# Weaving the scan of a linear-attention kernel with its other VectorE work, and moving sums, an inverse and the logits to other engines

## The chip, the cores and the metric

The kernel runs on one core of a Trainium2 chip. The metric is the time of one execution on the device in microseconds (us); three runs of the kernel before are shown, and one further execution was profiled. The core has a matrix engine (TensorE, PE in the rows; PEld is its weight load), VectorE (DVE), ScalarE (ACT), GpSimd (POOL) and the engine that issues transfers (SP). Each engine works through its own instruction list in order; semaphores join the lists.

## The reference: linear attention with a complex decay, then two mixtures of experts

```python
def _attn_ref(q, k, v, a_re, a_im):                 # batch 4, 8 heads, 768 tokens, 48 channels
    mag = np.sqrt(a_re * a_re + a_im * a_im)
    scale = np.minimum(mag, 0.999) / (mag + 1e-06)
    a_re_n, a_im_n = (a_re * scale, a_im * scale)
    for t in range(S):
        new_re = ar * S_re - ai * S_im
        new_im = ar * S_im + ai * S_re
        kv = np.einsum('bhd,bhe->bhde', k[:, :, t], v[:, :, t])
        S_re, S_im = (new_re + kv, new_im)
        y[:, :, t] = np.einsum('bhd,bhde->bhe', q[:, :, t], S_re)
```

The result is laid out as 3072 token rows of 384 numbers. A first mixture of 8 experts (384 to 1024 to 384, every expert for every token, weighted by a balanced softmax of `x @ w_gate`) follows, and then a second one in which each token goes to its best expert alone. Only the attention and the logits `x @ w_gate` are touched here.

## The kernel before, in words

**Units.** The attention stage works in 24 units: 4 batches of 6 chunks of 128 tokens, all 8 heads together. With c the chunk's number in its batch, a unit with c = 0 has no state to read, and one with c = 5 passes none on; these units are shorter. The decays of a batch are made by a prefix product (the scan) over 64 positions, outwards from the middle of every chunk, for all chunks of the batch at once.

**The scan.** It is split into 6 pieces of 11 steps (the last has 9). A step is three VectorE instructions, each pair joined by a dependence: a product of 192 columns (L286), then a difference and a sum of 48 columns (L288, L289), then the next step's product. A `Chain` puts a wait behind each of them. Each piece is preceded by `normalise`, five instructions that limit the magnitude (L274 to L279), whose input ScalarE makes with Square, Sqrt, Ln and Exp (`square`, `magnitude`). GpSimd adds the two squares between them (L236). The pieces of batch 0 run before the first unit. After that, each unit u carries one piece, number u + 7, so the last pieces are done in unit 16; units 17 to 23 carry none.

**A unit.** ScalarE copies the decays of a unit into place and squares them (`place_decays`, `squares`; L421 to L431). GpSimd adds real and imaginary squares (L243); VectorE inverts them (L311, 512 columns), multiplies q or k by the inverse (L319) and then by the decay for the left side (L182 on VectorE), while GpSimd does the right side (L182 on GpSimd). TensorE then turns k (L539, 4 + 4 transposes), computes the scores of the even heads (L524), alternates products for the state with scores of the odd heads (L529, L524), finishes the state products (L529), and, once VectorE has masked the scores (L327), computes y (L573, L577). ScalarE copies y; TensorE turns it to x (L587); ScalarE and VectorE make two parts of x, high and low (L480, L380). The logits come from nine small matmuls with the gate weights as the loaded operand (L510), are copied, and turned back (L515). VectorE updates the state (L339 to L348), which ScalarE spreads for the next unit (L489).

**Order.** The order on each engine is written out by hand. TensorE in unit u: k turns, even scores, odd scores with state products, y(u), logits(u-1), x turns(u), turn of the logits(u-1). VectorE in unit u: inverse for u+1, masks, scaling of u+1, state, six scan steps, low part of x, five scan steps, `normalise` of the next piece. ScalarE ends a unit with `magnitude`, `place_decays(u+2)` and `squares(u+2)`. The DMA queue of SP loads decays, q, k and v some units ahead; q and k of a buffer wait for both scaled halves (`half_by_dve`, `half_by_pool`).

In batch 0 ScalarE runs `magnitude(p)` and then `square(p + 2)` for each piece p, and `square(p + 2)` waits until `normalise(p)` is done, because both use the same two buffers (`p % 2`).

After the attention stage comes the dense mixture, which keeps TensorE busy, and then the routed one.

Of the kernel before, what the change touches and what calls it, by code (L numbers as in the profile page):

```python
# [109 lines left out]
def attention(nc, mem, banks, ident, causal, qk_in, v_in, a_in, w_gate, gate, first_half, weights_in):  # L110
# [15 lines left out]
    rcp = mem.at("inverse_square", [PT, 2, 2, PAIRS * MID], F32, mem.after)  # L126
# [14 lines left out]
    sc_a, sc_b, kt_re, kt_im, yb, kvb, xtb, ltb = banks  # L141
# [4 lines left out]
    wg, wg_hi, wg_lo, ltr = mem.gate_w  # L146
    lt_bank, lg_bank = ltb[0:E, 0:CH], ltb[:, CH:2 * CH]
# [7 lines left out]
    with ExitStack() as ctx:  # L155
# [8 lines left out]
        pre_part, pre_placed, sq_ready, sum_ready, inverted, div_ready, half_by_dve, half_by_pool = map(  # L164
            sem, ("unit_decay_part", "unit_decay_placed", "squares_ready", "sum_of_squares_ready", "inverted", "div_ready", "half_by_dve",
                  "half_by_pool"))
# [5 lines left out]
        gate_w_in, gate_w_hi, gate_w_split, lt_done, lt_placed, lg_done, lg_placed, weights_hi = map(  # L172
            sem, ("gate_w_in", "gate_w_hi", "gate_w_split", "logits_t_done", "logits_t_placed", "logits_done", "logits_placed",
                  "first_weights_hi"))
        block = ctx.enter_context(nc.Block())

        def scaled(engine, u, side):
            wide_of = lambda ap: ap.unsqueeze(2).to_broadcast([PT, 2, 2, PAIRS, MID])
            cols = slice(side * MID, side * MID + MID)
            source = qkn[:, u % 2, side, :, :].rearrange("p w (g i) -> p w g i", g=PAIRS)  # L180
            decay = pre[:, u % 2, side, :, :, :].unsqueeze(1).to_broadcast([PT, 2, 2, PAIRS, MID])
            return engine.tensor_tensor(qk[:, u % 2, :, :, :, cols], wide_of(source), decay, ALU.mult)  # L182

        @block.sync
        def _(sp):
# [10 lines left out]
            def rows(u):  # L196
                if u >= 2:
                    sp.wait_ge(half_by_dve, u - 1)
                    sp.wait_ge(half_by_pool, u - 1)
                sp.dma_start(qkn[:, u % 2, :, :, :].rearrange("p s w x -> p (s w x)"), qk_in[u, :, :]).then_inc(  # L200
                    qk_landed[u % 2], 16)
# [23 lines left out]
        def _(pool):  # L225
            nc.gpsimd.memset(eps[:, :], EPS).then_inc(eps_set, 1)
            nc.gpsimd.memset(ltr[:, :], 0.0)
# [4 lines left out]

            def add_squares_of_a(p):
                pool.wait_ge(squared, 2 * p + 2)
                n = span(p).stop - span(p).start
                nc.gpsimd.tensor_tensor(mags[:, p % 2, 0:n, :], mags[:, p % 2, 0:n, :], scls[:, p % 2, 0:n, :],  # L236
                                        ALU.add).then_inc(mag2_ready, 1)

            def add_squares(u):
                pool.wait_ge(sq_ready, u + 1)  # L240
                if u >= 2:
                    pool.wait_ge(half_by_dve, u - 1)
                nc.gpsimd.tensor_tensor(rcp[:, u % 2, :, :], sq[:, :, RE, :], sq[:, :, IM, :], ALU.add).then_inc(sum_ready, 1)  # L243

            def scale_right(u):
                pool.wait_ge(div_ready, u + 1)
                scaled(nc.gpsimd, u, RIGHT).then_inc(half_by_pool, 1)

            for p in range(NCH + 1):
                add_squares_of_a(p)  # L250
            add_squares(0)
            add_squares_of_a(NCH + 1)
            scale_right(0)
            add_squares(1)
            for u in range(UNITS):
                if u + 1 < UNITS:
                    scale_right(u + 1)
                if u + NCH + 2 < UNITS:
                    add_squares_of_a(u + NCH + 2)
                if u + 2 < UNITS:  # L260
                    add_squares(u + 2)

        @block.vector
        def _(dve):
# [3 lines left out]
            newton, step, chunk, state_step = (Chain(dve, s) for s in (newton_steps, scan_steps, w_steps, state_steps))  # L268

            def normalise(p):  # L270
                n = span(p).stop - span(p).start
                m, r, t = mags[:, p % 2, 0:n, :], scls[:, p % 2, 0:n, :], tmp[:, 0:n, :]
                dve.wait_ge(mag_ready, p + 1)
                newton(nc.vector.scalar_tensor_tensor(out=t, in0=m, scalar=EPS, in1=r, op0=ALU.add, op1=ALU.mult))  # L274
                newton(nc.vector.scalar_tensor_tensor(out=r, in0=t, scalar=-2.0, in1=r, op0=ALU.add, op1=ALU.mult))
                newton(nc.vector.scalar_tensor_tensor(out=m, in0=m, scalar=0.999, in1=r, op0=ALU.min, op1=ALU.mult))
                for t in range(2):
                    a = flat[:, p // NCH % 2, span(p), t, :]
                    last = nc.vector.scalar_tensor_tensor(out=a, in0=a, scalar=-1.0, in1=m, op0=ALU.mult, op1=ALU.mult)  # L279
                last.then_inc(normal_ready, 1)  # L280

            def scan(p, lo, hi):
                r = p // NCH % 2
                for j in range(max(span(p).start + lo, 1), min(span(p).start + hi, span(p).stop)):
                    last, here = flat[:, r, j - 1, :, :], flat[:, r, j, :, :]
                    step(nc.vector.tensor_tensor(prod[:, :, :, :], last.unsqueeze(1).to_broadcast([PT, 2, 2, LANES]),  # L286
                                                 here.unsqueeze(2).to_broadcast([PT, 2, 2, LANES]), ALU.mult))
                    nc.vector.tensor_tensor(here[:, RE, :], prod[:, 0, RE, :], prod[:, 1, IM, :], ALU.subtract)  # L288
                    step(nc.vector.tensor_tensor(here[:, IM, :], prod[:, 0, IM, :], prod[:, 1, RE, :], ALU.add))  # L289
                    if j == MID - 1:  # L290
                        dve.sem_inc(scanned, 1)

            def scan_first(p, lo, hi):
                if lo == 0:
                    dve.wait_ge(normal_ready, p + 1)
                scan(p, lo, hi)
# [16 lines left out]
            def scale(u):  # L313
                dve.wait_ge(inverted, u + 1)
                dve.wait_ge(qk_landed[u % 2], 16 * (u // 2 + 1))
                if u >= 2:
                    dve.wait_ge(y_done, u - 1)
                halves = qkn[:, u % 2, :, :, :].rearrange("p s w x -> p (s w) x")[:, 0:4:3, :]
                nc.vector.tensor_tensor(halves, halves, rcp[:, u % 2, :, :], ALU.mult).then_inc(div_ready, 1)  # L319
                dve.wait_ge(div_ready, u + 1)  # L320
                scaled(nc.vector, u, LEFT).then_inc(half_by_dve, 1)
# [10 lines left out]
            def update_state(u):  # L332
                b, c = divmod(u, NCH)
                dve.wait_ge(kv_done, kept(u) + 1)
# [10 lines left out]
                if not c:  # L345
                    dve.sem_inc(state_read, 1)
# [42 lines left out]
        def _(act):  # L389
# [68 lines left out]
            for u in range(UNITS):  # L458
# [7 lines left out]
                if p < UNITS:  # L466
                    square(p)
# [999 lines left out]
```

## Time and profile before

| | us |
|---|---|
| median of three runs | 2685.68 (2677.63 to 2690.08) |
| the profiled execution | 2684.36 |
| its span, first to last instruction | 2682.6 |

```profile
PE 2405.5 (90%) x13954; PEld 2332.6 (87%) x13955; DVE 1260.8 (47%) x2461; ACT 722.5 (27%) x1269; POOL 338.3 (13%) x249
PE   0386777889999999999999999999999999589998
DVE  7898888844444333333333333333333332465533
POOL 1222222221110110110110110110110100022221
PEclk9966655566999999999999999999999999699999
```

The first line gives the busy time of each engine over the whole span. In the others every digit is the busy share of one fortieth of the span (67 us) in tenths, and PEclk is the clock granted to TensorE, in tenths of full speed. The attention stage is the first ten digits. After it TensorE is busy throughout at full clock. Full speed is 2.4 GHz; the only other level in the records is half of it, 1.2 GHz.

### The profile page before, as it was taken

Reading aid. Unit: us, or ns where it says so; the run is one execution under the profiler, and the core shown is the slowest. Engines: PE = TensorE matmul, PEld = TensorE weight load, DVE = VectorE, ACT = ScalarE, POOL = GpSimd, SP = SyncE. Lnnn points to the kernel's source line nnn. Section 1 sums busy time; section 2 is a strip of 40 time slices with the busy share of each in tenths; the row PEclk is TensorE's granted clock in tenths of the full one; section 3 lists DMA queues with packets and bytes.
Section 4 is the critical chain, followed back from the end, with each engine's and each line's share of the span. In section 5 each row is a group of like instructions: output and inputs, shape, how many; then the busy total and the mean of one; then the engine's idle time right before and its main releaser. Section 6 shows DMA issues by size and latency. Waiting matters only on the chain. (4 is left out here: it accounts for less than half of the span.)

```text
span 2682.6 us, 40896 instructions
## 1 busy us (share of the span) xinstructions
PE 2405.5 (90%) x13954; PEld 2332.6 (87%) x13955; DVE 1260.8 (47%) x2461; ACT 722.5 (27%) x1269; POOL 338.3 (13%) x249
## 2 busy tenths in 40 slices
PE   0386777889999999999999999999999999589998
PEld 0376766778999999999999999999999999578897
DVE  7898888844444333333333333333333332465533
ACT  4535445332221121121111111211211212154322
POOL 1222222221110110110110110110110100022221
PEclk9966655566999999999999999999999999699999
DMA  3101111000100000000000000000000001243210
GB/s 119 35 29 65 48 47 56 33 33 12 48 24 0 24 24 0 24 23 0 23 23 0 23 23 0 23 23 0 23 23 0 24 24 54 97 141 125 85 41 21
DMA packets 44716, 96.79 MB, mean 36 GB/s; under 512 B 4101, under 2 KB 26651, under 8 KB 44640
## 3 DMA queue, kind: packets, MB, share of 16 engines
q1 hardware_dynamic: 40672, 84.97, 9.2%
q0 software_dynamic: 3968, 10.82, 1.2%
q8 instruction: 46, 0.75, 0.1%
q14 instruction: 30, 0.25, 0.0%
HBM read 161.83 MB, written 10.81 MB: 64 GB/s over the span
## 5 line engine op out<-in xcount | busy, mean ns | idle before, releaser
L875 PE MATMUL bank<-x_parts,w_hi 128*128 (+1 forms) x3072 | 782.8, 335 | 0.1
L760 ACT ACTIVATE h_hi<-bank 128x384 fp32r<-128x384 f32 x512 | 250.2, 492 | 1249.4 <-PE bank L875 1249.3
L829 DVE SCALAR_TENSOR_TENSOR h_lo<-bank,h_hi 128x384 fp32r<-128x384 f32 x512 | 284.0, 557 | 576.4 <-ACT h_hi L760 576.4
L875 PEld LDWEIGHTS bank<-x_parts,w_hi 128*128 128x128 f32 x3072 | 553.7, 188 | 0.2 <-DVEq L797 0.2
L875 PE MATMUL bank<-x_parts,w_lo 128*128 (+1 forms) x1536 | 513.5, 334 | 0.0
L887 PE MATMUL bank<-w_hi,h_hi 128*128 128x384 f32 x1536 | 513.3, 334 | 0.0
L887 PE MATMUL bank<-w_hi,h_lo 128*128 128x384 f32 x1536 | 513.1, 334 | 0.0
L887 PE MATMUL bank<-w_lo,h_hi 128*128 128x384 f32 x1536 | 513.0, 334 | 0.0
L849 DVE SCALAR_TENSOR_TENSOR mixed<-bank,gate,mixed 128x384 f32 (+1 forms) x336 | 207.5, 618 | 442.5 <-PE bank L887 442.5
L875 PEld LDWEIGHTS bank<-x_parts,w_lo 128*128 128x128 f32 x1536 | 288.7, 188 | 0.0
L887 PEld LDWEIGHTS bank<-w_lo,h_hi 128*128 128x128 f32 x1536 | 288.3, 188 | 0.0
L887 PEld LDWEIGHTS bank<-w_hi,h_hi 128*128 128x128 f32 x1536 | 288.3, 188 | 0.0
L887 PEld LDWEIGHTS bank<-w_hi,h_lo 128*128 128x128 f32 x1536 | 288.3, 188 | 0.0
L736 POOL TENSOR_TENSOR w_lo<-w_raw,w_hi 128x1536 fp32r<-128x1536 f32 x30 | 104.6, 3509 | 1340.6 <-ACT w_hi L750 1340.6
L524 PE MATMUL bank<-scaled_q_k 64*128 64x128 f32 x768 | 165.2, 379 | 0.0
L529 PEld LDWEIGHTS bank<-v_rows,scaled_k_rows 128*64 128x64 f32 x640 | 57.5, 211 | 108.8 <-issue 108.1
L529 PE MATMUL bank<-v_rows,scaled_k_rows 128*64 128x48 f32 x640 | 72.6, 313 | 88.0 <-issue 88.0
L524 PEld LDWEIGHTS bank<-scaled_q_k 64*128 64x128 f32 x768 | 137.1, 267 | 12.9 <-issue 5.9
L1356 PE MATMUL bank<-routed_w,routed_h 128*128 x744 | 136.9, 340 | 4.4 <-DVE routed_h L1325 1.6
L1369 PE MATMUL bank<-routed_w,routed_xt 128*128 x558 | 138.4, 402 | 1.5 <-DVE routed_xt L1299 1.3
L1356 PEld LDWEIGHTS bank<-routed_w,routed_h 128*128 128x128 f32 x744 | 127.8, 188 | 6.1 <-issue 6.0
L1369 PEld LDWEIGHTS bank<-routed_w,routed_xt 128*128 128x128 f32 x558 | 104.9, 192 | 23.5 <-issue 2.3
(197 smaller groups left out, 2292.2 us busy)
## 6 DMA issues: line engine op xcount, KB each, us to landing
routed_w_raw<-in_moe_w SPq DMA_DIRECT2D x64, 1536.0 KB, 7.8
w_raw<-in_moe_w SPq DMA_DIRECT2D x32, 768.0 KB, 6.0
q_k<-in_qk SPq DMA_DIRECT2D x24, 512.0 KB, 3.9
decay<-in_a SPq DMA_DIRECT2D x20, 528.0 KB, 5.4
v_rows<-in_v SPq DMA_DIRECT2D x24, 192.0 KB, 2.4
mixed_rows<-mixed SPq DMA_DIRECT2D x4, 1152.0 KB, 4.6
decay<-in_a SPq DMA_DIRECT2D x4, 432.0 KB, 4.6
routed_x<-mixed_rows,gather_now POOLq DMA_INDIRECT x31, 3.1
```

The source lines that it names most:

```text
L524: done = nc.tensor.matmul(by_side[h % 2][:, h // 2, :], qk[own(h), par, K, part, h // 2, :], qk[own(h), par, Q, part, h // 2, :], start=pa ...
L529: return nc.tensor.matmul(kv[own(h), part, h // 2, :], krow[:, part, h // 2, own(h)], vn[:, u % 3, h, :], start=True, stop=True)
L736: last = nc.gpsimd.tensor_tensor(parts[par][1][:, :, :], raw[:, :, :], parts[par][0][:, :, :].bitcast(F32), ALU.subtract)
L760: nc.scalar.activation(h_parts[par][0][:, c, :], h_bank[c], ACT.Relu).then_inc(h_hi, 1)
L829: nc.vector.scalar_tensor_tensor(out=h_parts[par][1][:, c, :], in0=h_bank[c], scalar=0.0, in1=h_parts[par][0][:, c, :].bitcast(F32), op0=A ...
L849: nc.vector.scalar_tensor_tensor(out=row, in0=y_bank[s], scalar=g, in1=row, op0=ALU.mult, op1=ALU.add).then_inc(y_added, 1)
L875: last = nc.tensor.matmul(h_bank[c].rearrange("p (u s) -> p u s", u=SUB), w1_parts[half][w][:, k, c * PT:(c + 1) * PT], mem.x[:, bass.ds(b ...
L887: last = nc.tensor.matmul(y_bank[s], h_parts[par][a][:, f, s * PT:(s + 1) * PT], w2_parts[half][w][:, f, :], start=m == 0, stop=m == len(t ...
L1356: last = nc.tensor.matmul(y_bank, hT[:, a, f, :], w2p[:, bass.ds(side, 1), b, f, :].rearrange("p s d -> p (s d)"), start=n == 0, stop=n == ...
L1369: last = nc.tensor.matmul(h_bank[g], xT[:, par, a, k, :], w1p[:, bass.ds(side, 1), b, k, g * BANK:(g + 1) * BANK].rearrange("p s f -> p (s ...
```

## The change

Names that tell what moves where:

- VectorE: each scan step is cut into `product(p, k)` and `sums(p, k)`, and nearly every gap between them holds another instruction of the unit (masks, inverse, scaling, state, `normalise`). The waits are placed ahead of the instruction that needs them and no longer behind the one that makes the value.
- The addition of the squares of a (`add_squares_of_a`) and the scaling of the right side move from GpSimd to VectorE. GpSimd keeps only the memsets at the start.
- The sum of squares of a unit is made on TensorE: two matmuls with the identity, 512 columns each, into a PSUM bank (`sum_squares`).
- The reciprocal is replaced by Ln and Exp on ScalarE (`guess_inverse`) and one Newton step of two VectorE instructions (`invert`).
- The logits have x as the loaded operand and the gate weights (8 columns) as the moving one, so that they come out in token rows; the copy and turn of the logits go away.
- On TensorE `logits(u-2)` and `turn_x(u-1)` move into the middle of unit u. On ScalarE the copy of y and the spreading of the state stand behind `magnitude`.
- In batch 0, `normalise(p + 1)` is woven into steps 2 to 6 of piece p, and the addition of squares p + 2 follows at step 7.

```diff
-            def invert(u):
-                dve.wait_ge(sum_ready, u + 1)
-                nc.vector.reciprocal(rcp[:, u % 2, :, :], rcp[:, u % 2, :, :]).then_inc(inverted, 1)
+            def invert(u, n):
...
+                if n == 0:
+                    dve.wait_ge(guess_ready, u + 1)
+                    nc.vector.tensor_tensor(trial[:, :, :], square_sums.rearrange("p (s x) -> p s x", s=2), rcp[:, :, :], ALU.mult).then_inc(inverted, 1)
+                else:
+                    dve.wait_ge(inverted, 2 * u + 1)
+                    nc.vector.scalar_tensor_tensor(out=rcp[:, :, :], in0=trial[:, :, :], scalar=-2.0, in1=rcp[:, :, :],
+                                                   op0=ALU.add, op1=ALU.mult).then_inc(inverted, 1)
...
+            for p in range(NCH):
+                product(p, 0)
+                sums(p, 0)
+                product(p, 1)
+                sums(p, 1)
+                product(p, 2)
+                normalise(p + 1, 0)
+                sums(p, 2)
+                product(p, 3)
+                normalise(p + 1, 1)
+                sums(p, 3)
...
+            for u in range(UNITS):
+                a, p = u + 1, u + NCH + 1
+                product(p, 0)
+                sums(p, 0)
+                product(p, 1)
+                mask(u, 0)
+                sums(p, 1)
+                mask(u, 1)
+                product(p, 2)
+                invert(a, 0)
+                sums(p, 2)
+                invert(a, 1)
+                product(p, 3)
                 if p + 1 < UNITS:
-                    normalise(p + 1)
+                    add_squares_of_a(p + 1)
+                sums(p, 3)
+                divide(a)
+                product(p, 4)
+                add_state(u)
+                sums(p, 4)
+                scale(a, LEFT)
+                product(p, 5)
+                decay_state(u, RE)
+                sums(p, 5)
+                decay_state(u, IM)
+                product(p, 6)
+                scale(a, RIGHT)
+                sums(p, 6)
+                new_state(u)
+                product(p, 7)
+                if u:
+                    x_low(u - 1)
+                sums(p, 7)
+                normalise(p + 1, 0)
...
+            def guess_inverse(u):
+                act.wait_ge(summed, u + 1)
+                if u:
+                    act.wait_ge(div_ready, u)
+                flat_rcp = rcp[:, :, :].rearrange("p s x -> p (s x)")
+                nc.scalar.activation(flat_rcp, square_sums, ACT.Ln).then_inc(log_ready, 1)
+                act.wait_ge(log_ready, u + 1)
+                nc.scalar.activation(flat_rcp, flat_rcp, ACT.Exp, scale=-1.0).then_inc(guess_ready, 1)
...
+            def sum_squares(u):
+                pe.wait_ge(sq_ready, u + 1)
+                if u:
+                    pe.wait_ge(inverted, 2 * u - 1)
+                for part in (RE, IM):
+                    last = nc.tensor.matmul(square_sums, ident[:, :], sq[:, :, part, :], start=part == RE, stop=part == IM)
+                last.then_inc(summed, 1)
...
                 for h in range(0, H, 2):
                     last = score(h)
                 last.then_inc(scored, 1)
+                if u + 1 < UNITS:
+                    sum_squares(u + 1)
+                if u >= 2:
+                    pe.wait_ge(y_copied, u)
+                    logits(u - 2)
...
+                if u:
+                    turn_x(u - 1)
                 if c:
                     pe.wait_ge(wide_ready, kept(u))
```

## Rows read from the trace of the kernel before

**Rows 1.** Busy time by stretch (us); columns: PE, PEld, DVE, ACT, POOL, granted clock, DMA.

```profile
402.00:469.00 67.00, 51.02 (x284) 45.83 (x284) 58.90 (x133) 34.92 (x55) 15.34 (x8) 0.58 0.17 56
```

**Rows 2.** Timeline, TensorE: start, duration (us), line, operation, records, idle before.

```profile
101.22 1.94 PE L539 MATMUL bank<-ident,scaled_q_k 128*128 128x128 f32 x8 [101.22 <-POOL scaled_q_k L182]
103.09 3.78 PE L524 MATMUL bank<-scaled_q_k 64*128 64x128 f32 x16
106.80 0.45 PE L529 MATMUL bank<-v_rows,scaled_k_rows 128*64 128x48 f32 x2
...
112.90 1.94 PE L529 MATMUL bank<-v_rows,scaled_k_rows 128*64 128x48 f32 x24
...
166.12 1.94 PE L529 MATMUL bank<-v_rows,scaled_k_rows 128*64 128x48 f32 x24
167.99 1.17 PE L573 MATMUL bank<-wide_state,scaled_q_k 128*128 128x96 f32 x4
...
174.84 0.32 PE L510 MATMUL bank<-x_parts,w_gate_hi 128*8 128x128 f32 x1
...
176.66 1.92 PE L539 MATMUL bank<-ident,scaled_q_k 128*128 128x128 f32 x8
...
556.16 1.91 PE L539 MATMUL bank<-ident,scaled_q_k 128*128 128x128 f32 x8
...
656.82 6.51 PE L524 MATMUL bank<-scaled_q_k 64*128 64x128 f32 x32
```

**Rows 3.** The same view: odd scores and state products in a stretch at 2.4 GHz.

```profile
621.20 0.29 PE L529 MATMUL bank<-v_rows,scaled_k_rows 128*64 128x48 f32 x2 [2.01 <-issue]
...
622.05 0.32 PE L529 MATMUL bank<-v_rows,scaled_k_rows 128*64 128x48 f32 x2
```

**Rows 4.** Busy time by stretch, two of 3 us in unit 22.

```profile
636.00:639.00 3.00, 3.00 (x23) 2.83 (x22) 0.56 (x1) 2.70 (x6) 0.00 (x0) 0.83 0.00 0
639.00:642.00 3.00, 0.99 (x9) 0.77 (x9) 0.00 (x0) 2.92 (x6) 0.85 (x1) 1.00 0.00 0
```

**Rows 5.** Timeline, VectorE, in unit 9.

```profile
345.41 0.69 DVE L327 SCALAR_TENSOR_TENSOR scores<-bank,causal 128x512 f32<-128x512 f32 x1 [1.24 <-PE bank L524]
346.02 0.68 DVE L319 TENSOR_TENSOR q_k<-q_k,inverse_square 128x512 f32<-128x512 f32 x1
346.74 1.22 DVE L182 TENSOR_TENSOR scaled_q_k<-q_k,unit_decay 128x1024 f32<-128x1024 f32 x1
...
352.00 0.36 DVE L347 TENSOR_TENSOR state<-state_by_re,state_by_im 128x192 f32<-128x192 f32 x1
352.27 0.35 DVE L348 TENSOR_TENSOR state<-state_by_re,state_by_im 128x192 f32<-128x192 f32 x1
...
352.77 0.36 DVE L286 TENSOR_TENSOR step_products<-decay 128x192 f32<-128x192 f32 x1
353.16 0.21 DVE L288 TENSOR_TENSOR decay<-step_products 128x48 f32<-128x48 f32 x1
...
353.52 0.36 DVE L286 TENSOR_TENSOR step_products<-decay 128x192 f32<-128x192 f32 x1
```

**Rows 6.** The instructions of line 344: count, min/median/max ns, first and last start.

```profile
L344 DVE TENSOR_TENSOR state_by_im<-state_sum,chunk_decay x16: 545/1550/1656, 145.7 to 651.4; 128x384 f32<-128x384 f32 x16
```

**Rows 7.** Timeline, ScalarE, at the end of a unit.

```profile
356.32 1.05 ACT L489 ACTIVATE wide_state<-state 64x384 f32<-64x384 f32 x2
...
361.71 1.06 ACT L421 ACTIVATE unit_decay<-decay 128x504 f32<-128x504 f32 x1
...
364.89 1.07 ACT L465 ACTIVATE scaled_k_rows<-bank 128x512 f32<-128x512 f32 x2
```

**Rows 8.** The same view, before the first unit.

```profile
18.45 0.64 ACT L398 ACTIVATE magnitude<-decay 128x528 f32<-128x528 f32 x1 [3.68 <-DVE decay L279]
...
23.67 0.64 ACT L408 ACTIVATE scale<-scale 128x528 f32<-128x528 f32 x1
```

**Rows 9.** Timeline, VectorE, before the first unit: the first step of piece 0.

```profile
18.39 0.36 DVE L286 TENSOR_TENSOR step_products<-decay 128x192 f32<-128x192 f32 x1
```

More of the change, by code:

```diff
@@ L267, in _, with add_squares_of_a @@
                                     ALU.subtract).then_inc(gate_w_split, 1)
-            newton, step, chunk, state_step = (Chain(dve, s) for s in (newton_steps, scan_steps, w_steps, state_steps))
-            def normalise(p):
+            newton, step, chunk, state_step, invert_step = (
+                Chain(dve, s) for s in (newton_steps, scan_steps, w_steps, state_steps, inverted))
+            def add_squares_of_a(p):
+                dve.wait_ge(squared, 2 * p + 2)
                 n = span(p).stop - span(p).start
[L272 to L280, printed above, removed]
@@ L282, in scan @@
-            def scan(p, lo, hi):
-                r = p // NCH % 2
-                for j in range(max(span(p).start + lo, 1), min(span(p).start + hi, span(p).stop)):
-                    last, here = flat[:, r, j - 1, :, :], flat[:, r, j, :, :]
-                    step(nc.vector.tensor_tensor(prod[:, :, :, :], last.unsqueeze(1).to_broadcast([PT, 2, 2, LANES]),
-                                                 here.unsqueeze(2).to_broadcast([PT, 2, 2, LANES]), ALU.mult))
+                nc.vector.tensor_tensor(mags[:, p % 2, 0:n, :], mags[:, p % 2, 0:n, :], scls[:, p % 2, 0:n, :],
+                                        ALU.add).then_inc(mag2_ready, 1)
@@ new lines, in _ @@
+            add_squares_of_a(0)
+            add_squares_of_a(1)
+            for n in range(5):
+                normalise(0, n)
+            for p in range(NCH):
[10 more added lines that the diff above has]
+                product(p, 4)
+                normalise(p + 1, 2)
+                sums(p, 4)
+                product(p, 5)
+                normalise(p + 1, 3)
+                sums(p, 5)
+                product(p, 6)
+                normalise(p + 1, 4)
+                sums(p, 6)
+                product(p, 7)
+                if p + 2 < NCH + 2:
+                    add_squares_of_a(p + 2)
+                for k in range(7, STEPS):
+                    sums(p, k)
+                    product(p, k + 1) if k + 1 < STEPS else None
@@ L388, in _ @@
+            x_low(UNITS - 1)
         @block.scalar
@@ L500, in _, with turn_x @@
         def _(pe):
+            def turn_x(u):
+                pe.wait_ge(y_copied, u + 1)
+                if u:
+                    pe.wait_ge(xhi_placed, u)
+                    pe.wait_ge(xlo_placed, u)
+                for kc in range(KC):
+                    last = nc.tensor.transpose(xt[:, kc, :], yrow[:, kc * PT:(kc + 1) * PT], ident[:, :])
+                last.then_inc(x_back, 1)
             def logits(u):
```

331 lines of the change are left out of this document (177 added, 154 removed).

## The prediction

> **What bounds the kernel now.** The page's slices show the attention stage in the first ten fortieths and TensorE full at 2.4 GHz behind it, so only a later or earlier end of that stage moves the total. Write S for the time at which TensorE begins a unit. The stage starts at S(0) = 101.2, reaches S(18) = 556.2 and S(23) = 656.8 [rows 2]. In the busy time by stretch VectorE works 58.9 of 67 us, TensorE 51.0 at a mean clock of 0.58 [rows 1]: up to unit 17 VectorE sets the pace. From S(18) on it has no scan left and TensorE sets it: 100.7 us for five units.
>
> TensorE alone, at 1.2 GHz, start to start [rows 2]: k turns 1.87 (101.22 to 103.09), even scores 3.71 (to 106.80), odd scores with state products 6.10 (to 112.90), last state products 1.87 (166.12 to 167.99), y 6.85 (to 174.84), logits with the turns of x and logits 1.82 (to 176.66). Sum 22.2, in a unit of 26.6. So VectorE hides at most 4 us behind which TensorE lies.
>
> **The clock.** A mean of 0.58 [rows 1] says that 2.4 GHz holds for (0.58 - 0.5)/0.5 = 16% of the time, 4.3 us of a 26.6 us unit. It comes after logits, x turns and k turns have run back to back, and much of it is spent over an idle engine: in 639 to 642 the clock is 1.00 and TensorE busy for 0.99 of 3 us [rows 4]. Back-to-back work alone does not bring it: the 32 half-height scores of unit 23 take 6.5 us, 0.203 each, with nothing between, still at 1.2 GHz [rows 2]. At 2.4 GHz two groups of odd scores and state products take (622.05 - 621.20) = 0.85 for one [rows 3], against 6.10/4 = 1.52: a factor of 1.8, less than 2.
>
> **VectorE.** Removed per unit: the inverse and GpSimd's share of the port. Line 344 takes 1.55 us in the median and 0.545 at its shortest [rows 6], the latter when GpSimd is idle; I take 0.55 for it and its twin L343. Weaving: an independent instruction starts 0.09 before the end of the one ahead (0.27 against 0.36), a dependent one 0.03 behind it (0.39 against 0.36) [rows 5]. A step is 0.75 (352.77 to 353.52) and becomes 0.27 + 0.26 = 0.53 where both gaps are filled. New costs start to start: 512 columns 0.61 (345.41 to 346.02), right scaling 1.14 (as the left, 1.22 less overlap), squares of a 0.62. Unit sum: 11 steps 5.8, masks 1.2, Newton step 1.2, divide 0.6, scalings 2.3, squares 0.6, state 2.0, low part of x 0.5, `normalise` 3.2: 17.4, instead of about 26. VectorE is no longer the bound by its busy time.
>
> The Trainium skill, page "VectorE: DVE Perf Modes", section "The DRAIN you can't avoid", says the next instruction does not start until the pipe is empty, whatever the waits. Rows 5 disagree with it for independent instructions (0.27 against 0.36); by the rule a step would stay at 0.75, the third rival below.
>
> **What is late next: a loop through three engines.** S(u+1) waits for the right scaling of u+1. That stands on VectorE behind mask 1 of unit u, which waits for the odd scores, which on TensorE now stand behind the new sums of squares and the logits.
>
> On VectorE, from mask 1: mask 0.61, half the Newton step twice 1.2, squares of a 0.62, divide 0.6, state sum 0.46, left 1.14, two decays 0.92, right 1.23, five products 5 x 0.27 and four sums 4 x 0.26: 9.2, with the odd dependence and two handovers 9.8. Before, the scaled halves came some 5 us after mask 1 and nobody waited.
>
> On TensorE, at 1.2 GHz: k turns and even scores 5.58. Sum of squares: a 128-column fp32 matmul is two records of 0.203 to 0.231 [rows 2]; two matmuls of 512 columns are 16 such, 3.25 to 3.7 us, at 2.4 GHz half; I take 3.4. They need ScalarE's squares of u+1: state 0.8 behind the right scaling, copy of y 0.5, spreading 1.05, decays and squares 3.2 (361.71 to 364.89) [rows 7], so they start at S + 5.8, just behind the scores. Logits: nine weight loads, 1.0. Then 6.1. Odd scores end at 5.8 + 3.4 + 1.0 + 6.1 = 16.3. The loop is 16.3 + 9.8 = 26.1 at 1.2 GHz: no gain. TensorE's own sum is 22.2 + 3.4 - 0.2 = 25.4.
>
> So the gain depends on the clock. The logits and x turns leave the k turns, which ends today's rise; in their place stand 3.4 us of full-height streaming, behind which the clock should rise, now over work that is waited for. I take a high stretch of 3.4 us (now 4.3) in four units of five. It saves 0.5 on the logits and 2.2 on the odd scores (2.9 us of stretch at factor 1.75): 2.7. Loop 26.1 - 0.8 x 2.7 = 24.0.
>
> Units with c = 5 have no k turns and state products, but the squares of the next batch wait for the scan's last step and start at S + 7.0: 7.0 + 3.4 + 1.0 + 3.3 + 0.1 and 8.2 on VectorE = 22.9, with the clock 21.6 (now 24.2); unit 17, without scan, 19.
>
> **Before the first unit.** Now a piece costs 12.8 (11 steps of 0.75, 3.6 for `normalise`, 1.0 behind GpSimd). Woven it would be 11.4 on VectorE. But `normalise(p+1)` now comes at step 2 of piece p, and its input is made by ScalarE only after `normalise(p)`: from 18.45 to 24.31 [rows 8]. VectorE reaches it at 18.4 + 1.1 = 19.5 [rows 9] and stalls 4.8. Then the cycle is: five weaves 0.63 + 4 x 1.27 = 5.7, ScalarE 6.0: 11.7 per piece. the first (for piece 1) at 24.4, the sixth (for piece 6, in piece 5) at 24.4 + 5 x 11.7 = 83; with 5.7 and two steps the scan ends at 90.7 (now 88.0). Then decays and squares of unit 0 3.2, sum on TensorE 3.4, squares of unit 1 1.1 (ahead of the guess in ScalarE's list), Ln and Exp 1.5, Newton 1.4, divide 0.7, scalings 2.4: S(0) = 104.6, 3.4 later than now.
>
> **The sum, on the profiled execution.** S(18) = 104.6 + 15 x 24.0 + 2 x 21.6 + 19 = 526.8 (now 556.2). Units 18 to 22: VectorE's part of the loop is 6.5 without the scan, so TensorE's sum binds, 25.4 less 2.7 = 22.7, unit 18 (no state read) 20.8: with one low unit 112 (now 100.7). S(23) = 638.8 against 656.8: 18.0 earlier; the end of unit 23 has one copy and turn less, 0.3. 2684.4 - 18.3 = 2666.1. The profiled execution lies 1.3 below the median, so 2667. Costed at nothing: Ln and Exp (ready at S + 11, wanted at S + 14; were TensorE faster by 3 us, they would be on the path), `magnitude` (needed at S + 27, ready at S + 24), DMA issues (they wait for the same events as before), x's two parts.
>
> **The rivals.**
> - *The clock stays at 1.2 GHz* (slower). Units have 4096 + 2048 columns of full height broken by half-height scores and the eight-column logits, and the existing rise is taken apart; if none comes, the loop is 26.1, c = 5 22.9, the tail 22.8 + 4 x 25.5. S(18) = 104.6 + 391.5 + 45.8 + 19.6 = 561.5, S(23) = 686.3, 29.5 later: 2715. It turns to slower once fewer than one unit in two sees the rise (29.5 against 47.5 us between no unit and four in five). For it: the 6.5 us of unit 23 at 1.2 GHz [rows 2]. Against: full-height work did raise it.
> - *The clock stays high from the sums of squares to the end of y.* Loop 22.5 (all odd scores at 2.4 GHz), c = 5 19.5, unit 17 16.5; TensorE then no longer binds the tail, 19.5 a unit. S(18) = 104.6 + 337.5 + 55.5 = 497.6, S(23) = 595: 2623. For it: TensorE would have hardly a gap. Against: y does not hold the clock up now. The Trainium skill, "TensorE: Matmul & The Clock Gate", Part 1, says that activity releases the throttle; a TensorE that hardly rests would give this rival, yet rows 2 and 4 show busy stretches at half clock.
> - *The weave hides nothing.* Nine gaps of 0.12 in the path from mask 1 come back, loop + 1.1: 15 x 1.1 = 17, so 2684, no change. For it: the 0.75 a step. Against: rows 5.
>
> **How the numbers follow.** Chances: forecast 0.45, clock low 0.15, clock high 0.2, weave without effect 0.2. The range takes in most of the two clock cases: 2625 to 2705. About 0.5%, 13 us, is what can be told from no change. Faster by more than that (below 2672): three quarters of the forecast's case 0.33, the high clock 0.2, a little of the third 0.02: 0.55. Slower (above 2699): low clock 0.14, 0.04 from the others: 0.18. Same: 0.27.
>
> **What would show it.** Right: S(0) near 104.6 with a first wait of VectorE of nearly 5 us in front of the second `normalise`; L343 and L344 at 0.55; VectorE waiting for the odd scores in every unit; units of 23 to 26 us by clock; the last five units slower than now. Wrong: S(0) before 98; a unit under 22 while the clock is low; VectorE above 80% busy; the sums of squares far from 3.4 us at 1.2 GHz; ScalarE's squares late by more than 1 us.

## The result, and the profile after

The changed kernel takes 2677.04 us (median of 20 runs, 2669.35 to 2681.53), the kernel before in runs beside it 2685.40 (20 runs, 2674.86 to 2690.08). The ratio is 0.9968 with a 95% interval of 0.9959 to 0.9976: 8.4 us faster, where 19 were forecast. The profiled execution took 2671.95 us, 5.1 below its own median; its last instruction comes 2669.9 after its first.

The page of the profile after: busy time per engine, then tenths per fortieth of the span.

```profile
PE 2485.4 (93%) x14026; PEld 2368.0 (89%) x14027; DVE 1155.6 (43%) x2533; ACT 747.7 (28%) x1293; POOL 188.1 (7%) x176
PE   0498999999999999999999999999999999589998
DVE  6876767533444333333333333333333332475533
POOL 0000000000110110110110110110110100022221
PEclk9965555565999999999999999999999999699999
```

GpSimd is gone from the first ten digits. VectorE has 105 us less to do over the span, TensorE 80 us more, and three of the clock digits of the attention stage are 5 where they were 6.

Busy time by stretch after: the stretch of [rows 1], then units 18 to 22, then unit 23.

```profile
402.00:469.00 67.00, 63.86 (x316) 53.58 (x314) 51.10 (x154) 38.54 (x60) 0.00 (x0) 0.56 0.15 48
526.00:642.00 116.00, 113.32 (x583) 95.65 (x581) 41.56 (x65) 37.07 (x64) 0.00 (x0) 0.59 0.08 26
642.00:667.00 25.00, 22.58 (x100) 21.05 (x99) 4.89 (x7) 4.90 (x10) 0.00 (x0) 0.50 0.01 1
```

TensorE is busy for 63.9 of 67 us (51.0 before), VectorE for 51.1 (58.9 before): they have changed places. In the last units TensorE rests for 2.7 of 116 us, so its sum alone counts there.

The starts of the units S(u), read from the first matmul of each: S(0) 104.3, S(18) 525.5, S(23) 642.2, and the dense mixture begins at 667.75. Before: 101.2, 556.2, 656.8 [rows 2] and 678.57. From unit 2 on, units with a scan take 23.7 to 24.0 us (about 26.6 before, but 22.2 where c = 0, so those two got 1.5 longer), units 5 and 11 with c = 5 take 24.0 (24.2), units 18 to 22 together 116.7 (100.7), unit 23 up to the dense mixture 25.6 (21.8). So 30.7 us were won up to S(18), 16.1 given back in the five units behind it and 3.8 in the last: the attention stage ends 10.8 earlier.

The timeline of TensorE after, unit 10 (start, duration, line, operation, records, idle before).

```profile
338.66 1.93 PE L649 MATMUL bank<-ident,scaled_q_k 128*128 128x128 f32 x8
...
344.23 3.78 PE L624 MATMUL bank<-squares,ident 128*128 128x512 f32 x4
347.02 0.99 PE L616 MATMUL bank<-w_gate_hi,x_parts 128*128 128x8 f32 x1
...
348.86 0.32 PE L640 MATMUL bank<-v_rows,scaled_k_rows 128*64 128x48 f32 x2
349.10 0.71 PE L635 MATMUL bank<-scaled_q_k 64*128 64x128 f32 x4
...
351.99 1.22 PE L635 MATMUL bank<-scaled_q_k 64*128 64x128 f32 x4
353.14 1.94 PE L640 MATMUL bank<-v_rows,scaled_k_rows 128*64 128x48 f32 x24
```

And VectorE from the second mask on, up to the start of the next unit at 362.5.

```profile
353.25 0.69 DVE L340 SCALAR_TENSOR_TENSOR scores<-bank,causal 128x512 f32<-128x512 f32 x1 [6.75 <-PE bank L635]
353.86 0.35 DVE L271 TENSOR_TENSOR step_products<-decay 128x192 f32<-128x192 f32 x1
354.12 0.68 DVE L308 TENSOR_TENSOR inverse_trial<-bank,inverse_square 128x512 f32<-128x512 f32 x1
...
358.26 1.22 DVE L333 TENSOR_TENSOR scaled_q_k<-q_k,unit_decay 128x1024 f32<-128x1024 f32 x1
359.66 0.55 DVE L362 TENSOR_TENSOR state_by_re<-state_sum,chunk_decay 128x384 f32<-128x384 f32 x1
...
361.11 1.21 DVE L333 TENSOR_TENSOR scaled_q_k<-q_k,unit_decay 128x1024 f32<-128x1024 f32 x1
```

The forecast loop is there: the odd scores end 14.6 us after S (338.66 to 353.25), VectorE has waited 6.75 us for them, and the next unit starts 9.3 us later, when the right scaling (361.11) is done. The four odd scores from 349.10 on take 0.71 a group, those at 351.99 take 1.22: the 2.4 GHz stretch covers three of four groups. "Loaded" are here the 15 units up to unit 16 whose c is not 5. Eleven of them have exactly one such stretch, 3.4 us long (347.9 to 351.3 here), which starts 8.4 to 9.7 us behind S; units 3 and 4 have a second, units 0 and 1 one of 10.2. Unit 17 (c = 5) has one as well, units 5 and 11 have none.

That the loop, and not TensorE's sum alone, sets the pace shows where c = 0 and TensorE has less to do. Unit 6 takes 23.7 too, and TensorE then waits 3.1 us for the right scaling. In a c = 5 unit it waits for the squares instead (unit 11).

```profile
267.35 1.97 PE L649 MATMUL bank<-ident,scaled_q_k 128*128 128x128 f32 x8 [3.14 <-DVE scaled_q_k L333]
```

```profile
369.24 3.78 PE L624 MATMUL bank<-squares,ident 128*128 128x512 f32 x4 [2.92 <-ACT squares L523]
```

The nine logits matmuls at 1.2 GHz, in unit 23, and those behind the last y.

```profile
645.88 0.37 PE L616 MATMUL bank<-w_gate_hi,x_parts 128*128 128x8 f32 x1
646.12 0.35 PE L616 MATMUL bank<-w_gate_lo,x_parts 128*128 128x8 f32 x1
...
647.89 1.01 PE L635 MATMUL bank<-scaled_q_k 64*128 64x128 f32 x3
```

```profile
660.72 0.35 PE L616 MATMUL bank<-w_gate_hi,x_parts 128*128 128x8 f32 x1
...
663.13 0.35 PE L616 MATMUL bank<-w_gate_hi,x_parts 128*128 128x8 f32 x1 [0.36 <-ACT gate L537]
...
667.75 1.01 PE L982 MATMUL bank<-x_parts,w_hi 128*128 128x384 f32 x2
```

From 645.88 to 647.89 nine of them take 2.0 us, 0.22 each, twice the 1.0 that the forecast gave them.

Before the first unit, VectorE meets the stall that was forecast.

```profile
24.67 0.71 DVE L245 SCALAR_TENSOR_TENSOR newton<-magnitude,scale 128x528 f32<-128x528 f32 x1 [4.84 <-ACT scale L501]
...
36.35 0.71 DVE L245 SCALAR_TENSOR_TENSOR newton<-magnitude,scale 128x528 f32<-128x528 f32 x1 [0.26 <-ACT scale L501]
```

### The profile page after: what moved, and what is told of

Same layout as the page of the kernel before. It is cut to its first block and busy times, and to the rows that moved or that the text cites. A ratio compares the mean times of both kernels' runs of the same rounds, so it can differ in the third digit from the quotient of the medians.

```text
span 2669.9 us, 41004 instructions
## 1 busy us (share of the span) xinstructions
PE 2485.4 (93%) x14026; PEld 2368.0 (89%) x14027; DVE 1155.6 (43%) x2533; ACT 747.7 (28%) x1293; POOL 188.1 (7%) x176
## 5 line engine op out<-in xcount | busy, mean ns | idle before, releaser
L843 POOL TENSOR_TENSOR w_lo<-w_raw,w_hi 128x1536 fp32r<-128x1536 f32 x30 | 104.6, 3510 | 1977.4 <-ACT w_hi L857 1977.4
L624 PE MATMUL bank<-squares,ident 128*128 128x512 f32 x96 | 86.7, 1057 | 106.2 <-ACT squares L523 106.2
L635 PE MATMUL bank<-scaled_q_k 64*128 64x128 f32 x768 | 171.2, 386 | 0.0
L635 PEld LDWEIGHTS bank<-scaled_q_k 64*128 64x128 f32 x768 | 144.4, 277 | 12.1 <-issue 6.4
L624 PEld LDWEIGHTS bank<-squares,ident 128*128 128x128 f32 x96 | 27.7, 318 | 135.4 <-ACT squares L523 109.6
```

The costliest lines, as they stand in the source:

```text
L624: last = nc.tensor.matmul(square_sums, ident[:, :], sq[:, :, part, :], start=part == RE, stop=part == IM)
L635: done = nc.tensor.matmul(by_side[h % 2][:, h // 2, :], qk[own(h), par, K, part, h // 2, :], qk[own(h), par, Q, part, h // 2, :], start=pa ...
L843: last = nc.gpsimd.tensor_tensor(parts[par][1][:, :, :], raw[:, :, :], parts[par][0][:, :, :].bitcast(F32), ALU.subtract)
```

## The experiments

Each is the changed kernel with one edit; e7 and e9 join several. Ratios are to the kernel before, run beside it, with the 95% interval; the changed kernel itself stands at 0.9968.

| edit | median us | ratio |
|---|---|---|
| e1 sums of squares on VectorE | 2625.25 | 0.9762 (0.9749 to 0.9774) |
| e3 logits as before | 2647.48 | 0.9848 (0.9823 to 0.9872) |
| e7 both | 2633.26 | 0.9802 (0.9789 to 0.9814) |
| e10 three logits matmuls of nine | 2646.44 | 0.9852 (0.9831 to 0.9873) |
| e2 reciprocal on VectorE | 2729.56 | 1.0173 (1.0157 to 1.0188) |
| e5 right scaling on GpSimd | 2711.60 | 1.0098 (1.0083 to 1.0114) |
| e6 no steps between mask and scaling | 2676.08 | 0.9966 (0.9953 to 0.9980) |
| e4 later `normalise` before the first unit | 2672.51 | 0.9948 (0.9935 to 0.9961) |
| e9 e1 and e4, scalings first | 2603.97 | 0.9706 (0.9689 to 0.9723) |

**e1: the sums of squares.** TensorE's two matmuls are taken out and VectorE adds the squares ahead of its first mask.

```diff
+            def add_squares(u):
+                dve.wait_ge(sq_ready, u + 1)
+                nc.vector.tensor_tensor(both[:, :, :], sq[:, :, RE, :], sq[:, :, IM, :], ALU.add).then_inc(summed, 1)
-            def sum_squares(u):
```

> The changed kernel, but each unit's sum of squares is one VectorE addition of 512 columns again placed ahead of mask 0, and not two matmuls with the identity. Theory: TensorE is full in nearly every unit (63.9 of 67 us), so its own sum decides; the two matmuls cost 3.4 us at 1.2 GHz, but they bring the one stretch at 2.4 GHz of each unit, worth 2.7 us. Without them the stretch goes: units of 23.0 (now 23.8), the units with c = 5, which have no stretch now, 17.8 (now 24.0), start of unit 0 some 3 us earlier: 2640 us, ratio to the kernel before 0.983. Rival: the matmuls cost their full time and the clock is the same without them: units of 20.4, 2590 us, 0.964. Second rival: the matmuls are hidden (the loop over VectorE sets the unit): 2675, 0.996.

Measured: 2625.25 us, between the two. Most loaded units take 22.9 and c = 5 units about 17, near the theory's 23.0 and 17.8; units 18 to 22 take 20.3 each, less than expected. Busy time by stretch and TensorE's timeline of e1:

```profile
402.00:469.00 67.00, 64.29 (x343) 58.39 (x344) 51.92 (x156) 36.95 (x57) 0.00 (x0) 0.55 0.12 40
```

```profile
407.54 1.94 PE L648 MATMUL bank<-ident,scaled_q_k 128*128 128x128 f32 x8
...
415.13 0.45 PE L639 MATMUL bank<-v_rows,scaled_k_rows 128*64 128x48 f32 x2
...
424.92 0.65 PE L687 MATMUL bank<-wide_state,scaled_q_k 128*128 128x96 f32 x4
```

The odd scores begin at S + 7.6 instead of S + 10.2, all of them now at 1.2 GHz. A rise comes behind the turns of x, over y (0.65 a group at 424.92), and in few units: a loaded unit costs TensorE's plain sum, 25.4 + 1.0 - 3.4 = 23.0. So in loaded units the rise that came with the squares had given back most of their price (0.9 a unit is won without them, 14 us). In units 5 and 11, where it never came, they cost 7 each: 3.5 for the matmuls and 3 for the wait in front of them. Behind S(18) they cost 3 each. The dense mixture starts 47.4 earlier: 1.9 by S(0), 14.2 in the 15 loaded units, 16.3 in the two c = 5 units and unit 17, 15.0 in units 18 to 22. The edit brings 52 us by the medians and 43 between the two profiled executions.

**e3: the logits as they were.** x is the moving operand again, with the copy and turn of the result.

```diff
-                    last = nc.tensor.matmul(lg_bank, x[:, kc, :], w[:, kc, :], start=n == 0, stop=n == len(terms) - 1)
+                    last = nc.tensor.matmul(lt_bank, w[:, kc, :], x[:, kc, :], start=n == 0, stop=n == len(terms) - 1)
```

> The changed kernel with the logits in their earlier form (gate weights loaded, x moving, the 8 x 128 result copied by ScalarE and turned back), at the place in the order where the change has them. Theory: the nine loads of x take 0.21 us each at 1.2 GHz against 0.11 for the moving form, so the new form costs 1.0 us more per unit where the clock is low, 0.5 where it is high, and some 3 us in the last unit: 2660 us, ratio 0.990. Rival: the form doesn't matter, or the added copy and turn cost as much as they save: 2677, 0.997.

Measured: 2647.48 us, but six runs spread from 2636.38 to 2663.78, and the profiled one is the slowest. TensorE's timeline of it:

```profile
413.44 0.31 PE L628 MATMUL bank<-x_parts,w_gate_lo 128*8 128x128 f32 x1
413.55 0.41 PE L628 MATMUL bank<-x_parts,w_gate_hi 128*8 128x128 f32 x2
413.76 0.31 PE L628 MATMUL bank<-x_parts,w_gate_lo 128*8 128x128 f32 x1
...
421.68 1.14 PE L708 MATMUL bank<-wide_state,scaled_q_k 128*128 128x96 f32 x4 [0.69 <-issue]
```

One matmul takes 0.11 us here (413.44, 413.55, two more to 413.76), half of the new form. Even so most loaded units of this execution take 24.4, longer than 23.8: the turn of the logits (0.2) is back, and there is a new gap of 0.7 in front of y. It comes from the edit's order on ScalarE: y waits for the copy of the logits, which stands behind the copy of x (e7 has the same order, and its trace names the wait). The old form in a better order was not tried. Unit 23 up to the dense mixture falls to 20.5 from 25.6, but its first 6.3 us and the second half of unit 22 run at 2.4 GHz (623.3 to 640.4), so that is not the price of the logits alone. C = 5 units fall to about 20, unit 5 with a rise of 10.2 us. The other five runs lie 5 to 27 us lower, at mean clocks of 0.911 to 0.932 against 0.909; where their rises fell this trace can't show.

**e7: both.**

```diff
+                nc.vector.tensor_tensor(both[:, :, :], sq[:, :, RE, :], sq[:, :, IM, :], ALU.add).then_inc(summed, 1)
+                    last = nc.tensor.matmul(lt_bank, w[:, kc, :], x[:, kc, :], start=n == 0, stop=n == len(terms) - 1)
```

> Both edits together: sum of squares as a VectorE addition, logits in the earlier form. Theory: TensorE's sum at 1.2 GHz is then 22.0 us a unit, as before the change; units of 22.0 to 22.3, c = 5 near 17: 2620 us, ratio 0.976. Rival: the loop over VectorE now binds at 23 and more: 2640, 0.983.

Measured: 2633.26 us, 8 us slower than e1 alone, with cheaper logits on TensorE. The stretch of [rows 1] in e7, and the wait of y in unit 23, where the engine ahead is named:

```profile
402.00:469.00 67.00, 65.61 (x344) 58.56 (x344) 50.42 (x152) 37.23 (x59) 0.00 (x0) 0.50 0.12 40
```

```profile
613.31 1.14 PE L705 MATMUL bank<-wide_state,scaled_q_k 128*128 128x96 f32 x4 [0.69 <-ACT gate L553]
```

TensorE is busy for 65.6 of 67 us and the granted clock is 0.50: no rise at all. Two things eat the saving. Loaded units take 23.2, no less than in e1, and both run their odd scores at 1.2 GHz: the odd scores end 1.0 us earlier, and the turn and the gap in front of y take it back. And of units 18 to 22 four take 23.2 to 23.4 against 20.3, for e1 has two stretches of 10.2 at 2.4 GHz and e7 none (only its first is short, 14.5 against 20.2, with the one rise). So the two savings don't add; why the rises stayed away was not tested.

**e10: three logits matmuls of nine.** The terms with the low parts of x and of the gate weights are left out.

```diff
-                terms = [(kc, x, w) for kc in range(KC) for x, w in ((hi_of(u), wg_hi), (hi_of(u), wg_lo), (lo_of(u), wg_hi))]
+                terms = [(kc, hi_of(u), wg_hi) for kc in range(KC)]
```

> The changed kernel with three of the nine logits matmuls per unit; the terms with the low parts of x and of the gate weights are left out. Theory: a matmul that loads a 128-column part of x costs 0.21 us at 1.2 GHz, so a unit is 1.3 us shorter where its logits run at 1.2 GHz, 0.65 where they run at 2.4; behind the start of unit 23 three logits lie on the path: 25.6 us there become 21.8. Total 14 to 20 us less: 2660 us, ratio 0.991. Rival (the price used in the forecast, 0.11 each): 0.65 and 0.33 us a unit and 2.0 in the end: 2668, 0.994.

Measured: 2646.44 us, 31 us less than the changed kernel, more than either. TensorE's timeline of unit 23:

```profile
622.37 0.80 PE L616 MATMUL bank<-w_gate_hi,x_parts 128*128 128x8 f32 x3
623.10 3.78 PE L635 MATMUL bank<-scaled_q_k 64*128 64x128 f32 x16
```

Three take 0.73 us, so six take 1.28, 0.21 each: the price is confirmed. The stage ends 26.9 us earlier: 9.0 by S(18), 14.5 in units 18 to 22, 3.4 in unit 23 (22.2). Unit 23 runs at 1.2 GHz throughout and shows the direct price: three sets of logits, 3 x 1.28 = 3.8. In the five units ahead of it the direct price is 5 x 1.28 = 6.4; the other 8 us come with more time at 2.4 GHz: 44 us of it in those units, with stretches of 20.5 and 17.1 us (from 509.4 and 540.1), where the changed kernel has 20.5 us, one stretch of 13.7 and two of 3.4.

**e2: the reciprocal back on VectorE.**

```diff
-                    nc.vector.tensor_tensor(trial[:, :, :], square_sums.rearrange("p (s x) -> p s x", s=2), rcp[:, :, :], ALU.mult).then_inc(inverted, 1)
+                    nc.vector.reciprocal(rcp[:, :, :], square_sums.rearrange("p (s x) -> p s x", s=2)).then_inc(inverted, 2)
```

> The changed kernel with the reciprocal on VectorE again (3.35 us, read from the PSUM sums) in place of Ln, Exp and the two instructions of the Newton step (1.2 us). Theory: these stand on the loop from mask 1 to the right scaling, which is as long as TensorE's own sum in the 17 units with scan steps; there a unit grows by 2.0 us, nothing in the last five: 2710 us, ratio 1.009. Rival: TensorE's sum alone decides and the loop has slack: 2677, 0.997.

Measured: 2729.56 us, slower than either expected. VectorE's instructions of e2 in the stretch of [rows 1] (busy, mean ns, idle before):

```profile
L308 DVE RECIPROCAL inverse_square<-bank 128x512 f32<-128x512 f32 x3 | 10.0, 3350 | 0.0
...
L336 DVE SCALAR_TENSOR_TENSOR scores<-bank,causal 128x512 f32<-128x512 f32 x5 | 3.4, 687 | 21.1 <-PE bank L628 21.1
```

3.35 us in place of 1.2 for the Newton step: 2.1 more on the path. The loaded units alternate between 25.9, which is 23.8 + 2.1, and 28.5: in every second one no rise falls on the odd scores. That VectorE rests for 21 us of 67 doesn't help, since it rests while it waits for the odd scores.

**e5: the right scaling on GpSimd.**

```diff
+            for u in range(UNITS):
+                pool.wait_ge(div_ready, u + 1)
...
+                nc.gpsimd.tensor_tensor(qk[:, u % 2, :, :, :, MID:CH], wide_of(source), decay,
+                                        ALU.mult).then_inc(half_by_pool, 1)
```

> The changed kernel with the right scaling on GpSimd again, 3.4 us from the end of the division, beside VectorE. Theory: VectorE's instructions with two inputs in SBUF stand still meanwhile, as the scan step of 1.33 us did before the change, so the left scaling and the state come later and nothing is gained: 2680 to 2695 us, ratio 0.999 to 1.003. Rival: the two run side by side, the loop gets 1.5 us shorter and TensorE's sum binds: 2674, 0.9955.

Measured: 2711.60 us, most loaded units between 26.9 and 28.3: much worse than both. The timelines of GpSimd and of VectorE in one unit of e5:

```profile
454.88 2.40 POOL L233 TENSOR_TENSOR scaled_q_k<-q_k,unit_decay 128x1024 f32<-128x1024 f32 x1 [24.87 <-DVE q_k L332]
```

```profile
454.98 0.55 DVE L362 TENSOR_TENSOR state_sum<-state,bank 128x384 f32<-128x384 f32 x1
455.45 1.91 DVE L294 TENSOR_TENSOR decay<-step_products 128x48 f32<-128x48 f32 x1
...
457.39 1.21 DVE L345 TENSOR_TENSOR scaled_q_k<-q_k,unit_decay 128x1024 f32<-128x1024 f32 x1
```

A difference of 48 columns, 0.20 us elsewhere, lasts 1.91, until 0.08 after GpSimd's instruction ends (454.88 + 2.40 = 457.28). Seventeen such differences of the run take 1.89 to 2.24. The one before it, which reads PSUM, takes its normal 0.55. So the two scalings ran one after the other, 2.4 + 1.2, rather than beside each other. Besides, the squares of this unit (S = 458.66) started at S + 7.4 (466.06) instead of S + 5.6, since ScalarE's part comes behind the later state.

**e6: no scan steps between the first mask and the right scaling;** all eleven stand behind it.

```diff
-                product(p, 0)
-                sums(p, 0)
-                product(p, 1)
                 mask(u, 0)
-                sums(p, 1)
                 mask(u, 1)
...
+                for k in range(6):
+                    product(p, k)
+                    sums(p, k)
```

> The changed kernel with no scan step between mask 1 and the right scaling: the eleven steps and normalise stand behind the new state. The loop over VectorE gets some 2.7 us shorter. Theory: TensorE is full (63.9 of 67 us), so its sum of 23.7 us a unit takes the loop's place: 2677 us, ratio 0.996. Rival: the loop alone binds and a unit falls to 21.4: 2637, 0.982.

Measured: 2676.08 us, the theory's answer. From unit 4 on, loaded units with a state to read stay at 23.3 to 23.9, though VectorE's part of the loop is shorter by the steps taken out of it (5 x 0.27 + 4 x 0.26 = 2.4): TensorE's own sum, 26.4 less the clock's 2.7, is as long as the loop. Where TensorE has less to do the shorter loop does show: units 6 and 12 (c = 0) take 21.5 instead of 23.7. But the c = 5 units grow to 27.1, as TensorE's timeline of unit 11 (S = 361.4) shows:

```profile
371.65 3.78 PE L604 MATMUL bank<-squares,ident 128*128 128x512 f32 x4 [6.42 <-ACT squares L503]
```

The squares of the next batch wait for the last scan step, and TensorE waits 6.4 us for them.

**e4: `normalise` at steps 6 to 10 in batch 0.** More of piece 0 stands ahead of the first `normalise` that has to wait.

```diff
-                normalise(p + 1, 0)
-                sums(p, 2)
...
+                for k in range(STEPS):
+                    product(p, k)
+                    if k >= 6:
+                        normalise(p + 1, k - 6)
```

> The changed kernel, but in batch 0 normalise(p+1) is woven into steps 6 to 10 of piece p instead of steps 2 to 6. Theory: the cycle of ScalarE and normalise stays 11.7 us a piece, but the first stall shrinks from 4.8 to 1.5 us and the scan ends 3.9 us earlier: unit 0 starts at 100.4 instead of 104.3, total 3.9 us less, ratio 0.9953 (the changed kernel has 0.9968). Rival: a piece costs more because normalise is ready later than it is now wanted: no gain, 0.997.

Measured: 2672.51 us, 4.5 less. The first stall shrinks from 4.84 to 1.82, and S(0) moves from 104.3 to 99.2. In the profiled execution units 2 and 3 take 26.3 instead of 23.7 and give it all back (the dense mixture starts at 667.4). Their odd scores run at 1.2 GHz; the rise from 163.3 to 170.1 comes over y, where nothing waits for it. TensorE's timeline of unit 2 (S = 142.67), up to the start of unit 3:

```profile
158.62 1.22 PE L617 MATMUL bank<-scaled_q_k 64*128 64x128 f32 x4
...
169.01 1.09 PE L631 MATMUL bank<-ident,scaled_q_k 128*128 128x128 f32 x8 [2.55 <-DVE scaled_q_k L333]
```

This is the loop without the clock's help: the odd scores end at S + 17.2, VectorE's part takes 9.2, and TensorE waits for it. The medians differ by 4.5, and the two intervals just touch (0.9935 to 0.9961 and 0.9959 to 0.9976); the profiled executions do not differ, so the gain is likely but seen in no trace.

**e9: what these point to.** VectorE adds the squares (e1), both scalings stand ahead of the state (e6's idea, with one scan step kept ahead of them), and batch 0 is ordered as in e4.

```diff
                 divide(a)
                 sums(p, 0)
                 scale(a, LEFT)
                 scale(a, RIGHT)
                 add_state(u)
                 product(p, 1)
                 decay_state(u, RE)
```

> Three edits on the changed kernel: sum of squares as a VectorE addition; both scalings ahead of the state and of nearly all scan steps; normalise in batch 0 at steps 6 to 10. Theory: with 3.4 us less on TensorE and 3.5 us less between mask 1 and the right scaling, the units with scan steps take what the last five take without the sums on TensorE, 20.3 to 23 us by the clock, instead of 22.9: 2605 us (2590 to 2625), ratio 0.970. Rival: ScalarE's list (squares for the next unit, then the rows of k) becomes late and a unit stays at 22.9: 2622, 0.976.

Measured: 2603.97 us, as expected, the fastest of all: 81 us under the kernel before. If the gains of e1 and e4 add, which e7 warns against, they give 2625.3 - 4.5 = 2620.8, and the order of the scalings brings some 17 more, where in e6, with the squares on TensorE, it brought nothing. The traces of e1 and e9 agree roughly: 4.5 are won by S(0), 20.4 in units 0 to 17, and 4.9 lost again in units 18 to 22. A stretch of e9:

```profile
603.00:670.00 67.00, 67.00 (x383) 67.00 (x383) 31.18 (x74) 13.84 (x25) 6.96 (x2) 0.98 0.12 43
```

The dense mixture starts at 600.4, so that this stretch, which in every other kernel here begins with attention, is full TensorE work at 0.98.

## Why the forecast was twice the gain

**Right in the single steps.** GpSimd's share of the port: line 362, the old 343 and 344, takes 0.55 in place of a median of 1.55 [rows 6]. The stall before the second `normalise` is 4.84 (4.8 forecast), the piece 11.7 (24.67 to 36.35), S(0) 104.3 (104.6). The loop through three engines is there: squares at S + 5.6 (5.8), VectorE's part 9.3 (9.8), unit 23.75 (24.0). The clock did as the middle case said, mostly one high stretch of 3.4 us a unit.

**Right by luck: S(18).** It came at 525.5, 1.3 before the forecast 526.8, but out of errors that cancel. At 1.2 GHz the loop had to end its odd scores at S + 16.3; units 2 and 3 of e4 end them at S + 17.2, because the logits take 1.0 more (below). Against that stood VectorE's part, 0.5 to 0.6 shorter than its forecast, a rise in all 15 loaded units instead of four of five (0.5 a unit), and units 0 and 1, which have no logits of an earlier unit in them (21.5 and 22.6).

**Wrong: the price of the new logits.** The step "Logits: nine weight loads, 1.0", and from it "TensorE's own sum is 22.2 + 3.4 - 0.2 = 25.4". Nine took 2.0 at 1.2 GHz, so the sum is 26.4. This is the step that failed. The forecast had carried over the old form's duration [rows 2], where x moves and eight columns of weights are loaded; with x loaded each costs 0.21, as e10 confirms by difference and e3 by the old form's 0.11. (The Trainium skill, page "TensorE: Matmul & The Clock Gate", section "LDWEIGHTS (loading the stationary operand)", counts a load by its columns, 128 / 1.2 = 107 ns: an estimate that the matmuls in the high stretch come near, at 0.12, while those at 1.2 GHz take twice as long. That eight loaded columns became 128 is what it would have pointed to.) Where they lay in the high stretch they took 1.0, not 0.5 (eight from 347.88 to 348.86), and used up more of it.

Behind S(18), where TensorE's sum binds, units 19, 21 and 22 take 23.7, 23.8 and 23.9 for a forecast 22.7. The five units missed their 112 by 4.7, but 112 was itself added up wrong: 20.8 + 4 x 22.7 = 111.6 has no low unit in it, and with unit 18 low (22.8 by the first rival's terms) it is 113.6. Unit 18 was the low one. The logits add 5 x 1.0, and unit 20, under the stretch of 13.7 us, is 2.1 shorter than its neighbours: 113.6 + 5.0 - 2.1 = 116.5 for 116.7 measured.

In unit 23 there are three sets of logits, one in mid-unit and two behind y (660.72 and 663.13), where the kernel before had two: I had overlooked the third. 3 x 2.0 - 2 x 1.0 = 4.0, against 4.1 by which it missed its 21.5. The x turns of unit 22 (0.95) moved into it as well, a term that the forecast put at nothing; the wait of 0.87 for the masked scores that the kernel before had there is gone, so the two about cancel. Going back to the old form alone would not win the 4.0: in e7, at 1.2 GHz throughout, unit 23 takes 25.0, since the copies and turns are back.

**Wrong in size: the c = 5 units.** Forecast 21.6 with the clock's help and 22.9 without, measured 24.0: neither has a rise (1.3), and the logits cost their 1.0 here too. Two of them and unit 17 (19.9 for 19) are 5.7, more than made up by the 15 loaded units (353.2 for 360).

**The rest.** From the dense mixture on the profiled execution took 2004.2 us, 1.6 less than before, and it lies 5.1 below its median where 0.9 were taken. So the median lies above the forecast by -1.3 (S(18)) + 4.7 + 4.1 - 1.6 + 4.2 = 10.1. Of this 8.8 is the miss of units 18 to 23, by the logits in the main as taken apart above, and 4.2 the offset between one execution and the median, which no view of one execution shows. (The terms before the first unit add up to S(0) = 104.4, where the forecast writes 104.6.)

**The rivals.** The clock neither stayed low nor high. "The weave hides nothing" gave 2684 by an extra 1.1 a unit; e6 takes most of the weave away from the path and loses nothing there, but it does so by moving the steps, so the filled gap itself is seen only in the timeline: the product at 353.86 is followed 0.26 later by an independent instruction at 354.12, though it takes 0.35. The Trainium skill, page "VectorE: DVE Perf Modes", qualifies the drain rule itself in its section "Two Vector instructions with no wait between them": only some placements of operands hold an instruction until all earlier ones are done. The 0.26 agrees with that, and the rival rested on half of the page. The Trainium skill, page "TensorE: Matmul & The Clock Gate", Part 1, says that activity releases the throttle; taken as busy time, the trace of e7 disagrees: busy for 65.6 of 67 us, and 0.50 throughout.

**What the change is worth by part.** The inverse on ScalarE and the right scaling on VectorE are what paid: undoing them costs 53 (e2) and 35 us (e5). The sums of squares on TensorE lost 52 us (e1), the logits in token rows 30 by the medians (e3; 8 between the profiled executions). Both lengthen TensorE's list, the engine that was already next in line. In each of these figures is what the edit did to the clock; e2 adds about 3.5 to a loaded unit, of which 2.1 is the reciprocal and the rest the rise missing in every second one. The weave of the scan was never taken out by itself.

## To carry to other kernels

Before work moves off the busiest engine, write down the loop that remains, engine by engine, and price what it adds to the engine that is next; here two matmuls, 3.5 us a unit together, cost 52 us in all more than one addition of 0.68 a unit on VectorE. Price a matmul by both operands: a swap of the loaded and the moving one changes the time even where the product is the same. In a stage that hovers between two clocks, expect single edits to miss: six of the nine here missed their theory by 12 to 20 us, in either direction, the other three came within 1.5. And measure combinations as such, since savings need not add (e7).

## What the runs showed of the hardware

- A matmul with a loaded operand of 128 x 128 in fp32r and 8 moving columns costs 0.21 to 0.22 us at 1.2 GHz and 0.12 at 2.4, the reverse (8 loaded, 128 moving) 0.11 at 1.2 GHz.
- A VectorE instruction that reads SBUF twice halts until GpSimd's running instruction, which reads SBUF too, is over, even one of 48 columns (e5: 0.20 became 1.91); one that reads PSUM beside SBUF does not (0.55 as always).
- The rises keep nearly to the unit's period: from unit 6 on the changed kernel has a stretch of 3.4 us every 23.9 us in units of 23.8, up to unit 17 and with one left out at unit 11. What brings a rise was not settled. It followed full-height streaming (the squares) or the turns of k and x. Without the squares rises were few (e1 six in the whole stage, e7 two), and with VectorE's part 2 us longer it fell on the odd scores only every second time (e2).
- One kernel's runs on one chip can differ by 27 us, with mean clocks that differ too (e3: 2636.38 at 0.923, 2663.78 at 0.909), while the kernel before, run beside it, stays within 5.
